# A fourth place in each of two rings of streamed weight chunks, in an attention and feed-forward kernel

**Trace summary.** The page is one execution under the profiler, slowest core; times in us unless marked ns, Lnnn a source line. Parts: engine busy times, 40 slices in busy tenths (PEclk is TensorE's granted clock), DMA queues, the critical chain, the costliest instruction groups (busy, mean ns, idle before and its releaser), DMA issues.

```text
span 1105.7 us, 24262 instructions
## 1 busy us (share of the span) xinstructions
PE 1059.6 (96%) x7880; PEld 981.7 (89%) x7880; DVE 921.5 (83%) x2035; ACT 773.6 (70%) x1896; POOL 630.0 (57%) x803
## 2 busy tenths in 40 slices
PE   5999798999999999999999999999999999999998
PEld 2455688999999999999999999999999999999987
DVE  3989998889999999998999999989999999982111
ACT  4777988777777777787777777867777777763221
POOL 4776899756655555666555556665555445543211
PEclk9999899999999999999999999999999999999999
DMA  9999799979985998699859986998589748954972
GB/s 270 332 368 343 238 342 340 316 242 325 327 283 171 322 330 270 213 360 363 288 170 316 333 274 209 333 360 317 175 293 328 248 150 312 311 209 144 332 230 95
DMA packets 129085, 309.11 MB, mean 280 GB/s; under 512 B 14272, under 2 KB 44992, under 8 KB 128960
## 3 DMA queue, kind: packets, MB, share of 16 engines
q1 hardware_dynamic: 128960, 307.55, 82.0%
HBM read 261.88 MB, written 45.61 MB: 278 GB/s over the span
## 4 chain that ended last, share of the span: by engine, by line
PE 65%; DMA 11%; DVE 10%; issue 4%; ACT 4%; POOL 3%; SPq 3%; POOLq 0%; ACTq 0%; DVEq 0%
DMA win<-win_split 9%; PE ps_h L1258 6%; PE ps_h L1260 6%; PE ps_h L1259 6%; PE ps_s L1145 5%; PE ps_x L1190 4%; PE ps_t L1160 4%; PE ps_h L1220 4%; DVE top L1043 4%; PE ps_y L1242 4%; PE ps_y L1244 4%; PE ps_y L1243 4%; DVE rest L1045 3%; PE ps_h L1222 3%; PE ps_h L1221 3%
## 5 line engine op out<-in xcount | busy, mean ns | idle before, releaser
L1043 DVE MAX8 top<-rest 128x8 f32<-128x576 f32 x432 | 310.5, 748 | 0.0
L870 POOL TENSOR_TENSOR g_lo<-gate,g_hi 128x256 fp32r<-128x256 f32 x216 | 159.7, 740 | 225.5 <-ACT g_hi L1008 225.1
L1045 DVE MATCH_REPLACE8 rest<-top,rest 128x576 f32<-128x576 f32 x288 | 213.2, 743 | 0.4
L1220 PE MATMUL ps_h<-x_hi,win 128*128 128x256 f32 x576 | 167.7, 291 | 9.1 <-DMA win<-win_split 8.9
L1242 PE MATMUL ps_y<-g_hi,wout 128*128 128x256 f32 x576 | 165.7, 288 | 3.9 <-POOL g_lo L870 3.9
L1258 PE MATMUL ps_h<-x_hi,w_hi 128*128 128x256 f32 x576 | 164.8, 286 | 4.1 <-DVE x_lo L1100 4.1
L1260 PE MATMUL ps_h<-x_hi,w_lo 128*128 128x256 f32 x576 | 162.8, 283 | 0.0
L1243 PE MATMUL ps_y<-g_lo,wout 128*128 128x256 f32 x576 | 162.7, 283 | 0.0
L1222 PE MATMUL ps_h<-x_hi,win 128*128 128x256 f32 x576 | 162.7, 282 | 0.0
L1244 PE MATMUL ps_y<-g_hi,wout 128*128 128x256 f32 x576 | 162.7, 282 | 0.0
L1221 PE MATMUL ps_h<-x_lo,win 128*128 128x256 f32 x576 | 162.6, 282 | 0.0
(11 more groups left out here) (84 smaller groups left out, 2785.5 us busy)
## 6 DMA issues: line engine op xcount, KB each, us to landing
win<-win_split SPq DMA_DIRECT2D x135, 512.0 KB, 6.4
wout<-wout_split SPq DMA_DIRECT2D x135, 512.0 KB, 5.3
wout<-w_dram SPq DMA_DIRECT2D x72, 512.0 KB, 4.6
k_split<-k_dram SPq DMA_DIRECT2D x64, 288.0 KB, 5.4
v_split<-v_dram SPq DMA_DIRECT2D x56, 320.0 KB, 5.3
v_dram<-v_split SPq DMA_DIRECT2D x32, 320.0 KB, 5.8
k_raw<-kT SPq DMA_DIRECT2D x64, 144.0 KB, 5.4
k_dram<-k_split SPq DMA_DIRECT2D x32, 288.0 KB, 5.4
```

Of the source, the lines that this page charges most:

```text
L870: nc.gpsimd.tensor_tensor(g_lo[:, n % NR, :], gate[:, n % NG, :], g_hi[:, n % NR, :].bitcast(F32), ALU.subtract).then_inc(g_split, 1)
L1043: nc.vector.max(best[:, 8 * n:8 * n + 8], sc if step == 0 else left).then_inc(topk_step[t % 2], 1)
L1045: nc.vector.match_replace(left, best[:, 8 * n:8 * n + 8], sc if step == 1 else left, BELOW_ALL).then_inc(topk_step[t % 2], 1)
L1220: nc.tensor.matmul(ps_h[:, f % 2, 0:UN], hi, xh, start=(c == 0), stop=False)
```

**Old kernel.**

| | before |
|---|---|
| time, median of 3 runs (lowest to highest) | 1105.01 us (1103.62 to 1105.63) |
| span of the profiled execution | 1105.7 us |
| TensorE matmul busy | 1059.6 us (96%) |
| VectorE busy | 921.5 us (83%) |
| ScalarE busy | 773.6 us (70%) |
| GpSimd busy | 630.0 us (57%) |
| moved by DMA | 309.11 MB, mean 280 GB/s |

**Task.**

```python
def _attn_ref(q, k, v):
    B, H, S, D = q.shape
    top_k = 32
    scale = 1.0 / np.sqrt(D)
    scores = scale * np.matmul(q, k.transpose(0, 1, 3, 2))
    kth = np.partition(scores, -top_k, axis=-1)[..., -top_k:-top_k + 1]
    mask = scores >= kth
    scores = np.where(mask, scores, -1000000000.0)
    scores = scores - np.max(scores, axis=-1, keepdims=True)
    attn = np.exp(scores)
    attn = attn / (np.sum(attn, axis=-1, keepdims=True) + 1e-09)
    return np.matmul(attn, v).astype(np.float32)

def _moe_ref(x, w_in, w_out):
    h = x @ w_in
    g = h * (1.0 / (1.0 + np.exp(-h)))
    return (g @ w_out).astype(np.float32)

def _moe2_ref(x, w1, w2, w3, w_out):
    a = x @ w1
    b = x @ w2
    h = a * b @ w3
    return (h @ w_out).astype(np.float32)
```

**Modification.** The rings `win` and `wout` have four places instead of three (NW = 4), each of 4 KB a partition. Chunk n goes into place (7 + n) mod 4, waits for the tile that read chunk n - 4, and is asked for at the position of that tile plus the same lag as before. The semaphores that count the loads and stores of a place follow. The listed places of the first requests stay, and belong to the same chunks. The scratch memory for dynamic DMA is given as 8192 bytes. What is left out of the diff replaces 3 by NW in the same way.

```diff
@@ -36,6 +36,7 @@

 NK, NV, NX = 4, 6, 6
 NG, NR = 4, 5
+NW = 4

@@ -54,12 +55,12 @@

 def kept_count(i):

-    return sum(1 for j in range(i + 1) if (chunk_fill(j) - chunk_fill(i)) % 3 == 0)
+    return sum(1 for j in range(i + 1) if (chunk_fill(j) - chunk_fill(i)) % NW == 0)


 def load_count(n):

-    return sum(1 for m in range(n % 3, n + 1, 3) if not is_direct(m))
+    return sum(1 for m in range(n % NW, n + 1, NW) if not is_direct(m))


 def on_vector(t):
@@ -492,14 +493,13 @@
     for c in range(4 * KC):
         out.append((LAG["W12"] + LAG["W12_PACE"] * 0.5 * c + LAG["W12_LOAD"], ("W12L", c)))
     out += [(LAG["W34"] + LAG["W34_PACE"] * m + LAG["W34_KEPT"], ("W34K", m)) for m in range(FC2)]
+    for n in range(NW - 1, NU * FC1):
+        out.append((MLP_AT["H", *divmod(max(n - NW, 0), FC1)] + LAG["WIN"], ("WIN", n)))
+    for n in range(NW - 1, NU * FC12):
+        u, f = divmod(max(n - NW, 0), FC12)
+        out.append((MLP_AT["Y" if f < FC1 else "O", u, f % FC1] + LAG["WOUT"], ("WOUT", n)))
     for (kind, u, f), p in MLP_AT.items():
-        if kind == "H" and FC1 * u + f + 3 < NU * FC1:
-            out.append((p + LAG["WIN"], ("WIN", FC1 * u + f + 3)))
-        elif kind == "Y":
-            out.append((p + LAG["WOUT"], ("WOUT", FC12 * u + f + 3)))
-        elif kind == "O":
-            if FC12 * u + FC1 + f + 3 < NU * FC12:
-                out.append((p + LAG["WOUT"], ("WOUT", FC12 * u + FC1 + f + 3)))
+        if kind == "O":
             if f == FC2 - 1:
                 out += [(p + LAG["OUT"], ("OUT", u, 0)), (p + LAG["OUT"] + 0.01, ("OUT", u, 1))]
     return in_order("sync", out)
@@ -522,7 +522,7 @@
         with nc.sbuf_tensor("w_raw", [P, 4, 512], F32) as w_raw:
             pass
         x2_hi, x2_lo = sb("x2_hi", [P, KC, UN], F32R), sb("x2_lo", [P, KC, UN], F32R)
-        win, wout = sb("win", [P, 3, 2, 512], F32R), sb("wout", [P, 3, 2, 512], F32R)
+        win, wout = sb("win", [P, NW, 2, 512], F32R), sb("wout", [P, NW, 2, 512], F32R)
         ident = sb("ident", [P, P])

         q_raw = sb("q_raw", [P, 2, 3 * P])
...
@@ -592,11 +592,11 @@
         def w_place_free(eng, fill, part):

             kept = win_kept if part == 0 else wout_kept
-            before = fill - 3
+            before = fill - NW
             if before < 0:
                 return
             if before < AHEAD_CHUNKS:
-                eng.wait_ge(kept[before % 3], 16 * kept_count(before))
+                eng.wait_ge(kept[before % NW], 16 * kept_count(before))
                 return
             n = before - AHEAD_CHUNKS
             u, f = divmod(n, FC1 if part == 0 else FC12)
@@ -607,15 +607,15 @@
             else:
                 eng.wait_ge(o_step, FC2 * u + f - FC1 + 1)
             if is_direct(n):
-                eng.wait_ge(kept[before % 3], 16 * kept_count(UNIT0[n]))
+                eng.wait_ge(kept[before % NW], 16 * kept_count(UNIT0[n]))

         def w_kept(eng, n, kept):

             if n < FC1:
-                eng.wait_ge(kept[chunk_fill(UNIT0[n]) % 3], 16 * kept_count(UNIT0[n]))
+                eng.wait_ge(kept[chunk_fill(UNIT0[n]) % NW], 16 * kept_count(UNIT0[n]))
             elif n == FC1 or n == FC12:
-                for place in range(3):
-                    last = max(i for i in range(FC1) if chunk_fill(i) % 3 == place)
+                for place in range(NW):
+                    last = max(i for i in range(FC1) if chunk_fill(i) % NW == place)
                     eng.wait_ge(kept[place], 16 * kept_count(last))

         def k_place_free(eng, e):
@@ -688,7 +688,7 @@
                                  v_dram[H * b + h]).then_inc(v_back[e % NV], 16)

             def load_win(n):
-                place = (AHEAD_CHUNKS + n) % 3
+                place = (AHEAD_CHUNKS + n) % NW
                 w_place_free(sp, AHEAD_CHUNKS + n, 0)
                 w_kept(sp, n, win_kept)
                 c = UNIT0[n] if n < FC1 else n % FC1
...
@@ -1307,7 +1307,7 @@
         "w3T": np.ascontiguousarray(moe2_w3.T),
         "wo2": np.ascontiguousarray(moe2_w_out),
     }
-    nc = bacc.Bacc("TRN2", target_bir_lowering=False, num_devices=1)
+    nc = bacc.Bacc("TRN2", target_bir_lowering=False, num_devices=1, dynamic_dma_scratch_size=8192)
     args = [nc.dram_tensor(n, a.shape, F32, kind="ExternalInput").ap() for n, a in arrays.items()]
     out = nc.dram_tensor("out", (TOKENS, DM), F32, kind="ExternalOutput").ap()
     build(nc, *args, out)
```

More of the change, by code:

```diff
@@ L575, in build @@
         w12_rounded, w12_ready = sem("w12_rounded"), sem("w12_ready")
-        win_kept, wout_kept = [sem(f"win_kept{n}") for n in range(3)], [sem(f"wout_kept{n}") for n in range(3)]
-        win_loaded, wout_loaded = [sem(f"win_loaded{n}") for n in range(3)], [sem(f"wout_loaded{n}") for n in range(3)]
+        win_kept, wout_kept = [sem(f"win_kept{n}") for n in range(NW)], [sem(f"wout_kept{n}") for n in range(NW)]
+        win_loaded, wout_loaded = [sem(f"win_loaded{n}") for n in range(NW)], [sem(f"wout_loaded{n}") for n in range(NW)]
         w34_summed, w34_rounded, w34_split = sem("w34_summed"), sem("w34_rounded"), sem("w34_split")
@@ L751, in _ @@
                     i, part = op[1], op[2]
-                    place = chunk_fill(i) % 3
+                    place = chunk_fill(i) % NW
                     ring, split, done = (win, win_split, win_kept) if part == 0 else (wout, wout_split, wout_kept)
@@ L900, in _ @@
                     w_place_free(act, chunk_fill(i), part)
-                    nc.scalar.copy((win if part == 0 else wout)[:, chunk_fill(i) % 3, 0, :],
+                    nc.scalar.copy((win if part == 0 else wout)[:, chunk_fill(i) % NW, 0, :],
                                    w_raw[:, (2 * i + part) % 4, :]).then_inc(w_rounded[part], 1)
```

**Outcome.** The kernel now needs 1.0% less time.

| | before | after |
|---|---|---|
| time, median (lowest to highest) | 1105.32 us (1103.62 to 1105.66, 4 runs) | 1094.58 us (1094.43 to 1095.36, 4 runs) |
| ratio to before | | 0.9898 [0.9877, 0.9920] |
| span of the profiled execution | 1105.7 us | 1092.8 us |

The change makes the kernel 1.0% faster, 10.7 us by the medians. The time of a run lies 1.7 to 1.9 us over its span wherever both are given, so the profiled execution of before (span 1105.7 us) was some 2 us slower than its median; the two traces lie 12.9 us apart, and 2.2 us of that are not in the medians.

What follows compares the result with a forecast made beforehand. TensorE was taken to bound the kernel, so only its idle time before matmuls waiting for a chunk could be won: 1105.0 - 8.9 + 4.4 = 1100.5 us, range 1096.5 to 1105.5 us.

Steps and rivals of the forecast that it cites:

- The mechanism: At the H matmuls: TensorE bounds; each win request names a chunk one tile later, giving about 4 us more, over twice the longest wait.
- the 8.9 us: TensorE's idle time before H matmuls waiting for win chunks, 14 times, longest 1.7 us; nearly all of it was to go.
- What was said to come back: At the same H matmuls: perhaps half, 4.4 us, returns as waits for x_lo, g_lo or pT, VectorE being busy too.
- no matmul waited for a w_out chunk from DRAM: At TensorE's matmuls: no wait for a wout chunk from the DRAM copy, so no gain was summed there.
- The rival: Around 120 to 240 us: earlier win transfers bunch, delaying k_split or w1/w2 by a few us; 1108 us; slower given 0.10.

**Why the prediction was right in direction and too small in size.**

The main cause of the 10.7 us is that TensorE hardly waits for w_in chunks at its H tiles any more: the waits were 8.9 us in front of matmuls and 13.7 us in the queue of weight loads before, and after the change a first trace shows neither and a second one 0.2 and 0.9 us. With four places in both rings and only the w_in requests held back to their old time, the kernel took 1105.32 us, the time of before (1104.96 us), and the 13.7 us were back.

**The mechanism was right.** The prediction said that TensorE bounds the kernel, that what can be won is its idle time before H matmuls and not the 9% that w_in transfers have in the chain of waits, and that a request one tile earlier covers the longest wait. Over the last 120 w_in chunks the request came a median of 7.8 us before the H tile's first matmul in the trace of before and 11.6 us in that of the changed kernel; the longest wait was 1.9 us. The chain of before shows how close the old distance was (start, length):

```profile
486.53 0.33 SPq L709
486.90 7.64 DMA win<-win_split
494.59 0.38 PE ps_h L1220
```

SyncE was let go at 486.53 us by the Y tile that freed a w_out place, asked for a w_out chunk and at 486.90 us for the w_in chunk, whose H tile could start only at 494.59 us: issue and landing took all of these 8 us. The w_in chunk's own place had been free for some 3 us by then, since the last matmul of the H tile that had used it started at 483.21 us. So the request stood behind the wait for the other ring's place, and over those 120 chunks it came a median of 2.1 us after the last matmul of that H tile had started. Whether a w_in request moved ahead of that wait would save as much without a fourth place, no run shows. With four places in both rings and the order of the requests left as before, the kernel took 1096.75 us (against 1106.11 us): the freer places alone bring most of the gain. Landings ranged from 4.0 to 11.1 us with a median of 6.4 us. By the Trainium skill, "SBUF — State Buffer", section "The DMA setup-cost knee", a transfer costs about 2 us plus its bytes at 436 GB/s, which makes an estimate of 3.2 us for these 512 KB. The quickest landing here took 4.0 us and the median is twice the estimate; for the depth of a ring the measurement decides.

**The term that failed is the 8.9 us.** The prediction took the idle time in front of matmuls for the cost of a wait. By the starts of the same matmuls in both traces the H tiles gained 11.6 + 1.8 = 13.4 us behind 200 us, where that idle time was 8.1 us, and 1.0 us at one tile before: 14.4 us where the sum had 8.9. The idle time is short because a matmul is shown 0.28 us long while the next starts after 0.12 us. At one stall the idle time was 0.43 us, the wait of the weight load 0.64 us and the delay of the stream 0.69 us. The weight loads' own wait, 13.7 us in all, stood in the table of waits of the trace before and is the right size. The kernel with late w_in requests, whose trace lies near its median, gives the same against the changed kernel: 9.0 us less of idle time in front of H matmuls, 13.6 us by the starts. So this step alone is some 4.6 to 5.5 us, where the prediction of 1100.5 us missed the 1094.58 us by 5.9 us.

**What was said to come back was too much.** The prediction let 4.4 us return as waits for x_lo, g_lo or pT, on the ground that VectorE is busy 94 us of 100. The other matmuls lost only 2.5 us behind 200 us, mostly at P times V (1.4 us) and at Y (1.0 us). VectorE's busy share did not tell its slack here: in the same order of work it kept up with TensorE, at 94.8 instead of 94.6 us busy of the 100 behind 800 us. That is 1.9 us. In the first pair of traces the misses add up to 8.5 us (5.5, 1.9 and some 1.1 before 200 us), more than the 5.9 us of the time, mainly because the trace of before was some 2 us slower than its median.

**A small gain was not in the sum, and it is open.** In the traces 2.1 us are won before 200 us. The tile at 159 us that waited for a w_in chunk accounts for 1.0 us of it; the rest comes in smaller steps up and down, most of them at waits for other engines' results. The granted clock between 100 and 200 us was 0.95 before and 0.98 after (columns: us busy of TensorE's matmuls and weight loads, of VectorE, ScalarE and GpSimd, then granted clock, DMA share, GB/s):

```profile
100.00:200.00 100.00, 87.20 (x607) 77.27 (x608) 93.81 (x201) 85.38 (x207) 87.12 (x100) 0.95 0.90 312
```

```profile
100.00:200.00 100.00, 87.72 (x626) 77.22 (x626) 94.57 (x203) 87.34 (x212) 89.37 (x101) 0.98 0.91 322
```

But the clock did not win it. The lead is 0.0 us at 140 us and 1.8 us at 160 us, and between the two the granted clock is full in both kernels (before, then after):

```profile
140.00:150.00 10.00, 9.06 (x75) 8.78 (x74) 8.62 (x20) 9.70 (x24) 9.68 (x12) 1.00 0.92 319
150.00:160.00 10.00, 8.91 (x70) 8.28 (x70) 9.89 (x20) 8.38 (x23) 9.47 (x11) 1.00 1.05 355
```

```profile
140.00:150.00 10.00, 9.64 (x81) 9.47 (x80) 8.56 (x19) 9.73 (x23) 9.65 (x10) 1.00 1.01 353
150.00:160.00 10.00, 9.31 (x74) 8.74 (x74) 9.92 (x23) 8.89 (x23) 9.22 (x11) 1.00 1.05 360
```

Where before has a clock of 0.86 and the changed kernel 1.00, between 170 and 180 us, the lead rises to 2.7 us at 175 us and is back at 2.0 us at 180 us. All seven traces of changed kernels lead the one trace of before at 200 us, by 0.1 and 1.2 us with four places for w_in alone and by 1.1 to 2.9 us in the five with four w_out places. The trace of before is itself some 2 us slower than its median, and the kernel with four places for w_out alone led by 1.6 us there and still took 1106.56 us against 1106.11 us of before. So this gain may lie partly in the one slow trace of before, and what the fourth w_out place has in it stays open.

**The two rings are not worth the same.** The prediction noted that no matmul waited for a w_out chunk from DRAM, and the w_out ring alone indeed gave nothing (ratio 0.9995 [0.9977, 1.0013]). With the w_in ring alone the kernel took 1097.24 us and with both 1094.78 us, timed together. So the w_in ring carries 7.7 us and the w_out ring 2.5 us on top of it, part of that at 0.9 us of waits of weight loads for w_out chunks, which come up only when the w_in waits are gone. Where the rest of the 2.5 us comes from is open in part: about half of it is there before 200 us.

**The rival was wrong.** Requests that come through earlier and bunch with those of keys and w1/w2 between 120 and 240 us were to slow the kernel to 1108 us. DMA moved 322 instead of 312 GB/s between 100 and 200 us, and the changed kernel led by 2.1 us there.

**What to carry to other kernels.**

Read a stall of TensorE from the wait of its weight loads or from the distance between matmul starts, not from the idle time before matmuls: with matmuls that are shown longer than their distance, idle time misses a part of each stall, here 0.2 us of each of some 20. Compare the time from a request to the tile that needs it with the longest landings under load, not with their median (here a chunk was asked for 7.8 us ahead in the median before and 11.6 us after, and landings took 6.4 us in the median and up to 11.1 us), and deepen the ring whose consumer waits first; then look again, because a second ring may only then begin to matter. If one queue issues everything and waits in order, a chunk's request can be held back by a wait for another ring's place, and a place that comes free sooner moves every request behind it, even when the order stays.

**What was not expected of the hardware.**

The kernels that wait for w_in chunks also spread more from run to run. The times ranged over 7.6 and 4.6 us in two sets of 13 runs of before and over 8.5 us in 10 runs of the kernel with late w_in requests; the changed kernel stayed within 1.2 us in 8 runs (1094.39 to 1095.57 us). That the waits are the cause is not shown: four places for w_in alone, with 0.3 us or less of these waits, still ranged over 2.4 and 3.7 us in four runs each. The landing of the same 512 KB ranged from 4.0 to 11.1 us, while the DMA engines were 74 to 90% busy in each 100 us between 100 and 1000 us. And which H tiles waited changed from run to run: between the traces of before and of the kernel with w_out alone, 10 H tiles behind 200 us gained 5.3 us and 11 lost 6.1 us, counting steps of 0.15 us and more.
